# Second weights of passes 1 to 3 loaded into the first weights' buffer, and two pairs of first weights split on GpSimd

### Which function is being tuned?

```python
# attention with k and v mean-pooled by 8 along the sequence; B, H, S, D = 8, 8, 576, 64
k_p = k.reshape(B, H, Sp, pool, D).mean(axis=3)
v_p = v.reshape(B, H, Sp, pool, D).mean(axis=3)
attn = softmax(q @ k_p^T / sqrt(D));  x = attn @ v_p      # then x as (4608, 512)
# two feed-forward layers, d_model 512, d_ff 2048
h = x @ w_in;    g = h * sigmoid(h);                 x = g @ w_out
h = x @ w_in2;   g = h * clip(h + 3, 0, 6) / 6;      out = g @ w_out2
```

### Which lines change?

Second weights of passes 1 to 3 land in the four half slots of `w1_raw` in place of `y_stage`. Tiles 0 to 3 are requested at the end of the pass before, ahead of its last four stores in SyncE's order, once VectorE has split pairs 2 and 3 of the first weights; tiles 4 to 7 follow in the new pass's first step, as GpSimd frees the slots. Pairs 0 and 1 of the first weights are rounded at places 4 and 5 (before: U + 1 and U + 3) and split on GpSimd; pairs 2 and 3 are rounded at U + 12 and U + 16 and split on VectorE at U + 18 and U + 21 (before: U + 21 and U + 24 for both).

```diff
--- before.py
+++ after.py
@@ -118,7 +118,26 @@
 
 
 
-W1_AT = [U + 1, U + 3, U + 21, U + 24]
+
+W1_ROUND_AT = [4, 5, U + 12, U + 16]
+W1_SPLIT_AT = [U + 18, U + 21]
+
+
+def w1_splits(ps, p):
+
+    return 2 * max(p, 1) if ps == 0 else 6 + 4 * (ps - 1) + 2 * (p - 1)
+
+
+def w1_pool_splits(ps, p):
+
+    return 2 if ps == 0 else 4 * ps - 2 + 2 * (p + 1)
+
+
+def w2_landings(ps, f):
+
+    if ps == 0:
+        return f // 2 + 1
+    return (4 if f % 4 < 2 else 0) + 2 * (ps - 1) + f // 4 + 1
 
 
 def next_at(s):
@@ -230,7 +249,7 @@
         first_q_loaded = [sem(f"first_q_loaded{i}") for i in range(CT)]
         w1_first_loaded = [sem(f"w1_first_loaded{i}") for i in range(NPAIR)]
         w1_loaded = [sem(f"w1_loaded{i}") for i in range(2)]
-        w2_loaded = [sem(f"w2_loaded{i}") for i in range(2)]
+        w2_loaded = [sem(f"w2_loaded{i}") for i in range(4)]
         kv_loaded = [sem(f"kv_loaded{i}") for i in range(2)]
         q_loaded = [sem(f"q_loaded{i}") for i in range(2)]
         x_loaded = sem("x_loaded")
@@ -308,6 +327,13 @@
                 return w1_raw0[:, p], w1_sum0[:, p, 0:3]
             return w1_raw[:, p % 2], w1_sum[:, p % 2]
 
+        def w2_source(ps, f):
+
+            if ps == 0:
+                return y_stage[:, f % 2], w2_loaded[f % 2]
+            c = f % 4
+            return w1_raw[:, c // 2, c % 2 * 2:c % 2 * 2 + 2, :].rearrange("p a n -> p (a n)"), w2_loaded[c]
+
         def w1_blocks(raw):
 
             return raw[:, 0:2, 0:P], raw[:, 0:2, P:], raw[:, 2:4, 0:P], raw[:, 2:4, P:]
@@ -347,22 +373,25 @@
                     sp.dma_start(w1_raw0[:, p], src).then_inc(w1_first_loaded[p], 16)
                 else:
                     if p >= 2:
-                        sp.wait_ge(w1_split, 6 + (ps - 1) * 8 + 2 * (p - 1))
+                        sp.wait_ge(w1_split_pool, w1_pool_splits(ps, p - 2))
                     elif ps == 1:
                         sp.wait_ge(x_stored, 16 * (TILES - FIRST))
                         sp.wait_ge(kv_pooled, HEADS)
                     else:
-                        sp.wait_ge(w1_split, 6 + (ps - 1) * 8)
+                        sp.wait_ge(w2_split, ps * NF)
                     sp.dma_start(w1_raw[:, p % 2], src).then_inc(w1_loaded[p % 2], 16)
 
-            def load_w2(ps):
+            def load_w2(ps, f):
                 layer, row = ps // 2, ps % 2 * NF
-                for f in range(NF):
+                dst, landed = w2_source(ps, f)
+                if ps == 0:
                     if f >= 2:
-                        sp.wait_ge(w2_split, ps * NF + f - 1)
-                    elif ps:
-                        sp.wait_ge(y_stored[f], 16 * 2 * NB * ps)
-                    sp.dma_start(y_stage[:, f % 2], w_out_rows[layer][:, row + f, :]).then_inc(w2_loaded[f % 2], 16)
+                        sp.wait_ge(w2_split, f - 1)
+                elif f < 4:
+                    sp.wait_ge(w1_split, w1_splits(ps, 2 + f // 2))
+                else:
+                    sp.wait_ge(w2_split, ps * NF + f - 3)
+                sp.dma_start(dst, w_out_rows[layer][:, row + f, :]).then_inc(landed, 16)
 
             def load_x(s):
                 ps, blk = divmod(s, NB)
@@ -419,12 +448,14 @@
             for c in (2, 3):
                 sp.dma_start(x_rows[:, 0:2, c * P:(c + 1) * P], x_out[:, 2 * (c - 2):2 * (c - 1), :])\
                     .then_inc(x_first_stored, 16)
-            load_w2(0)
+            for f in range(NF):
+                load_w2(0, f)
 
             for s in range(STEPS):
                 ps, blk = divmod(s, NB)
                 if ps and blk == 0:
-                    load_w2(ps)
+                    for f in range(4, NF):
+                        load_w2(ps, f)
                 if ps % 2:
                     load_part(s)
                 if s < FREE:
@@ -438,6 +469,8 @@
                 if blk == NB - 1 and ps + 1 < PASSES:
                     load_w1(ps + 1, 2)
                     load_w1(ps + 1, 3)
+                    for f in range(4):
+                        load_w2(ps + 1, f)
                 for j in range(NK):
                     store_y(s, j)
                 if blk == NB - 2 and ps + 1 < PASSES:
@@ -483,10 +516,18 @@
                         pool.wait_ge(pv_done, b * CT)
                 nc.gpsimd.tensor_tensor(dst, src[:, :D], src[:, D:2 * D], ALU.add).then_inc(kv_pooled, 1)
 
+            def split_w1(ps, p):
+                raw, sums_ = w1_source(ps, p)
+                n = 2 * (ps * NPAIR + p)
+                pool.wait_ge(w1_rounded, n + 1)
+                nc.gpsimd.tensor_tensor(w1r_lo[:, p], raw, w1r_hi[:, p].bitcast(fp32), ALU.subtract).then_inc(w1_split_pool, 1)
+                pool.wait_ge(w1_rounded, n + 2)
+                nc.gpsimd.tensor_tensor(w1s_lo[:, p], sums_, w1s_hi[:, p].bitcast(fp32), ALU.subtract).then_inc(w1_split_pool, 1)
+
             def split_w2(ps):
                 for f in range(NF):
                     pool.wait_ge(w2_rounded, ps * NF + f + 1)
-                    nc.gpsimd.tensor_tensor(w2_lo[:, f], y_stage[:, f % 2], w2_hi[:, f].bitcast(fp32), ALU.subtract)\
+                    nc.gpsimd.tensor_tensor(w2_lo[:, f], w2_source(ps, f)[0], w2_hi[:, f].bitcast(fp32), ALU.subtract)\
                         .then_inc(w2_split, 1)
 
             nc.gpsimd.memset(ident[:], 0.0).then_inc(ident_ready, 1)
@@ -504,19 +545,19 @@
                     .then_inc(v_added, 1)
             sums(0, 0)
             sums(0, 1)
-            raw, sums_ = w1_source(0, 1)
-            pool.wait_ge(w1_rounded, 3)
-            nc.gpsimd.tensor_tensor(w1r_lo[:, 1], raw, w1r_hi[:, 1].bitcast(fp32), ALU.subtract).then_inc(w1_split_pool, 1)
-            pool.wait_ge(w1_rounded, 4)
-            nc.gpsimd.tensor_tensor(w1s_lo[:, 1], sums_, w1s_hi[:, 1].bitcast(fp32), ALU.subtract).then_inc(w1_split_pool, 1)
+            split_w1(0, 1)
             sums(0, 2)
             sums(0, 3)
             split_w2(0)
             for n in range(HEADS):
                 pool_head(n)
             for ps in range(1, PASSES):
-                for p in range(NPAIR):
-                    sums(ps, p)
+                sums(ps, 0)
+                sums(ps, 1)
+                split_w1(ps, 0)
+                split_w1(ps, 1)
+                sums(ps, 2)
+                sums(ps, 3)
                 if ps == 2:
                     nc.gpsimd.memset(three[:], 3.0).then_inc(three_ready, 1)
                 split_w2(ps)
@@ -550,12 +591,10 @@
                 ps, blk = divmod(s, NB)
                 n = s * NPAIR + p
                 if blk == 0:
-                    if ps == 0 and p == 1:
-                        pe.wait_ge(w1_split_pool, 2)
-                    elif ps == 0:
-                        pe.wait_ge(w1_split, 2 * max(p, 1))
+                    if p == 1 or ps and p == 0:
+                        pe.wait_ge(w1_split_pool, w1_pool_splits(ps, p))
                     else:
-                        pe.wait_ge(w1_split, 6 + (ps - 1) * 8 + 2 * p + 2)
+                        pe.wait_ge(w1_split, w1_splits(ps, p))
                 if p == 0:
                     pe.wait_ge(x_split, 4 * s + 2)
                 if n >= 2:
@@ -811,13 +850,14 @@
                 nc.scalar.activation(w1s_hi[:, p], sums_, ACT.Copy).then_inc(w1_rounded, 1)
 
             def round_w2(ps, f):
-                act.wait_ge(w2_loaded[f % 2], 16 * (ps * NF // 2 + f // 2 + 1))
+                src, landed = w2_source(ps, f)
+                act.wait_ge(landed, 16 * w2_landings(ps, f))
                 if ps:
                     act.wait_ge(acc_done, NK * NB * ps)
                 else:
                     act.wait_ge(v_added, 3)
                     act.wait_ge(k_next_summed, 1)
-                nc.scalar.activation(w2_hi[:, f], y_stage[:, f % 2], ACT.Copy).then_inc(w2_rounded, 1)
+                nc.scalar.activation(w2_hi[:, f], src, ACT.Copy).then_inc(w2_rounded, 1)
 
             def evacuate(s, j):
 
@@ -973,8 +1013,8 @@
                             relu_rest(s, p)
                     if blk == 0 and 1 <= place <= NF:
                         round_w2(ps, place - 1)
-                    if blk == NB - 1 and ps + 1 < PASSES and place in W1_AT:
-                        round_w1(ps + 1, W1_AT.index(place))
+                    if blk == NB - 1 and ps + 1 < PASSES and place in W1_ROUND_AT:
+                        round_w1(ps + 1, W1_ROUND_AT.index(place))
                     for j in range(NK):
                         if ps % 2 == 0 and place == evac_at(s, j):
                             evacuate(s, j)
@@ -1173,8 +1213,8 @@
                             split_g(s, 3)
                     if s == 0 and place == 1:
                         split_w1(0, 3)
-                    if blk == NB - 1 and ps + 1 < PASSES and place in W1_AT:
-                        split_w1(ps + 1, W1_AT.index(place))
+                    if blk == NB - 1 and ps + 1 < PASSES and place in W1_SPLIT_AT:
+                        split_w1(ps + 1, 2 + W1_SPLIT_AT.index(place))
```

### What does the profiler show before the change?

One profiled execution on the slowest core, in us unless ns is written; L12 is line 12 of the kernel. 1 busy time (PEld: TensorE's weight loads), 2 busy tenths in 40 slices (PEclk: granted clock), 3 DMA queues, 4 the chain that ended last, 5 costly groups with the idle time before them and its releaser, 6 DMA issues. The chain is left out here.

```text
span 1783.4 us, 27222 instructions
## 1 busy us (share of the span) xinstructions
PE 1703.2 (96%) x10992; PEld 1518.4 (85%) x10992; DVE 1041.1 (58%) x1578; ACT 728.3 (41%) x1180; POOL 307.3 (17%) x421
## 2 busy tenths in 40 slices
PE   5778999999999999999999999999999999999999
PEld 4668788788788989999999889999999899999998
DVE  6745565565465456555555765555555776666664
ACT  3544454454454443333333444433444533333332
POOL 3563254254220240000000320000001400000000
PEclk7889999999999999999999999999999999999999
DMA  7232243243221232222222231111112332212221
GB/s 172 75 106 82 82 112 89 81 118 97 81 84 45 95 119 71 72 83 81 86 95 90 75 107 48 48 48 48 48 48 71 92 122 71 71 71 71 77 78 60
DMA packets 130293, 145.95 MB, mean 82 GB/s; under 512 B 47992, under 2 KB 74872, under 8 KB 130168
## 3 DMA queue, kind: packets, MB, share of 16 engines
q1 hardware_dynamic: 80424, 128.08, 22.2%
q10 hardware_dynamic: 49744, 16.13, 3.6%
HBM read 96.99 MB, written 47.19 MB: 81 GB/s over the span
## 5 line engine op out<-in xcount | busy, mean ns | idle before, releaser
L992 DVE TENSOR_TENSOR x_sum<-xy,x_sum 128x256 f32<-128x256 f32 x144 | 60.7, 422 | 227.7 <-ACT x_sum L749 227.7
L1025 DVE TENSOR_TENSOR g_lo<-g_raw,g_hi 128x1024 fp32r<-128x1024 f32 x144 | 184.2, 1281 | 6.4 <-ACT g_raw L761 6.4
L531 PE MATMUL xy<-xr_hi,w1r_hi 128*128 128x256 f32 x576 | 167.8, 291 | 11.7 <-DVE x_sum L992 6.3
L749 ACT COPY x_sum<-xy 128x256 f32<-128x256 f32 x144 | 52.5, 366 | 299.7 <-PE xy L533 299.6
L605 PE MATMUL acc<-g_hi,w_hi 128*128 128x512 f32 x400 | 173.3, 433 | 0.0
L532 PE MATMUL xy<-xr_lo,w1r_hi 128*128 128x256 f32 x576 | 163.6, 284 | 0.0
L533 PE MATMUL xy<-xr_hi,w1r_lo 128*128 128x256 f32 x576 | 163.6, 284 | 0.0
L606 PE MATMUL acc<-g_lo,w_hi 128*128 128x512 f32 x400 | 162.1, 405 | 0.0
L607 PE MATMUL acc<-g_hi,w_lo 128*128 128x512 f32 x400 | 161.3, 403 | 0.0
L1016 DVE TENSOR_TENSOR g_raw<-zw,x_sum 128x512 f32<-128x512 f32 x144 | 99.2, 689 | 102.4 <-PE zw L533 102.4
L461 POOL TENSOR_TENSOR w_sum<-w_raw 128x256 f32<-128x256 f32 x16 | 17.2, 1074 | 771.4 <-DMA w_raw<-in_moe_w_in_dram 771.4
(11 more groups left out here) (184 smaller groups left out, 4851.8 us busy)
## 6 DMA issues: line engine op xcount, KB each, us to landing
partial<-y_stage SPq DMA_DIRECT2D x72, 256.0 KB, 2.0
y_part<-partial SPq DMA_DIRECT2D x18, 1024.0 KB, 5.9
x_raw<-first_layer_t SPq DMA_DIRECT2D x18, 1024.0 KB, 7.7
x_raw<-attended_t SPq DMA_DIRECT2D x10, 1024.0 KB, 8.1
first_layer_t<-y_stage SPq DMA_DIRECT2D x36, 256.0 KB, 2.0
out_dram<-y_stage SPq DMA_DIRECT2D x36, 256.0 KB, 2.0
w_raw<-in_moe_w_in_dram SPq DMA_DIRECT2D x16, 512.0 KB, 4.4
y_stage<-in_moe_w_out_dram SPq DMA_DIRECT2D x32, 256.0 KB, 2.6
```

What stands on the lines that cost most here:

```text
L531: nc.tensor.matmul(dst, s_hi[i], m_hi[i], start=first and i == 0, stop=False, skip_group_check=True)
L1025: nc.vector.tensor_tensor(g_lo[:, p], g_raw[:, p % 2], g_hi[:, p].bitcast(fp32), ALU.subtract)\
```

### How fast was the old version?

| what | value |
|---|---|
| median of 3 runs (lowest to highest) | 1788.66 us (1784.32 to 1789.85) |
| the profiled execution: its own time, its span | 1785.52 us, 1783.4 us |
| mean granted TensorE clock | 0.977 of full speed |
| PE busy | 1703.2 us (96%) |
| DVE, ACT, POOL busy | 1041.1, 728.3, 307.3 us |
| DVE L1025, split of `g`, 128x1024 | x144, mean 1281 ns |
| POOL L509 and L511, the split of one pair of first weights on GpSimd (pass 0 only) | 2698 ns and 2267 ns |
| POOL L489, split of one second-weight tile | x32, mean 1547 ns |
| second-weight tile, issue to landing | 256 KB, median 2.6 us |

### What did the forecast say?

TensorE, busy 96% of the span, was taken to bound the kernel. Of at most about 12 us recoverable (8.5 idle, 3.4 lower clock), 3.5 was taken off: 8.5 us gained, 1780 us predicted, range 1775 to 1788.

### Faster or slower?

The kernel needs nearly the same time, 0.46% less.

Over seven runs each, the changed kernel took 1778.02 us (1775.76 to 1782.49) against 1787.06 us (1784.32 to 1789.85) before: ratio 0.9954, 95% interval 0.9940 to 0.9967. By that ratio it is 8.2 us faster (interval 5.9 to 10.7 us; the two medians lie 9.0 us apart), and the forecast was 8.5 us. The profiled execution spans 1776.2 us, 7.2 us less than before.

What follows compares the result with a forecast made beforehand.

Steps and rivals of the forecast that it cites:

- The sum: Starts of later passes: 8.5 us idle plus 3.4 us lower clock, at most about 12; less 3.5, 8.5 us gained.
- Both waits should mostly go: Later passes' starts: ScalarE's waits for the first second-weight tile (up to 7.1 us) and GpSimd's sums (4.12 us) mostly vanish.
- 4 x 256 KB of loads just before the last stores may keep some 1 us of idle at each start: SyncE's queue before later passes: added second-weight loads may keep some 1 us idle per start, within 3 to 4 us taken off.
- GpSimd's splits as a cost: Splits of about 5 us a pair beside VectorE's chunk chain; VectorE's split 1.75 us against 1.28; within 3 to 4 us off.
- The strongest way to the other side: GpSimd's 30 us of splits slow VectorE, costing 9 us; stuck stores keep old idle; about 1794 us; slower given 0.05.

Runs made afterwards that it cites:

- the version with later rounding: The first-weight part alone, with pairs 0 and 1 rounded at places 5 and 6 in place of 4 and 5; ratio 0.9962 (0.9949 to 0.9975).

### Why was the prediction right, and what it had in the wrong place?

**The main cause.** The kernel became 8.2 us faster because the last pair of first weights is fetched, summed and rounded before the last evacuations of a pass, no longer among them. Before, ScalarE waited 4.12 us for the sums of that pair. In passes 0 and 2 the evacuations were queued behind it on ScalarE; in pass 1 they were queued on VectorE behind splits that waited for that rounding. TensorE then waited for the chain behind the evacuations: 1.70, 0.95 and 2.54 us in the first b chunk of the three later passes. With the first-weight part alone (new places, pairs 0 and 1 split on GpSimd, second weights landing in `y_stage` as before) the kernel is 10.9 us faster (ratio 0.9939), so that part carries the whole gain. Within it, GpSimd's splits are what does it: they free the weight buffer 7 to 8 us earlier, measured against the work around them (at the first start at 610.1 us, before at 617.0). With the same places and the splits back on VectorE at U + 1 and U + 3 the kernel was as slow as before (ratio 1.0005) and the wait of 4.12 us was back. That it is the buffer freed early and not the work taken off VectorE is read from these waits. A run that separates the two was not made, nor one with VectorE's splits at an earlier place.

**The sum: right to 1.5 us.** The prediction took 12 us as the most that could come back (8.5 us of idle time and 3.4 us of lower clock at the starts), kept 3 to 4 us as lost, and said 8.5 us. The idle time before was in fact 8.97 us: the window read for the second start began inside its first wait. In the trace the idle time at the starts fell by 5.1 us (8.97 to 3.85), the two windows with a granted clock of 0.96 are at 1.00 (3.4 us), and 1.5 us of new idle time appeared in the last step of pass 2: 7.0 us, of 7.2 us of span. So 5.35 us stayed lost, not 3.5. That the measured ratio came within 0.3 us of the forecast is partly luck, for its interval runs from 5.9 to 10.7 us.

**"Both waits should mostly go": right, but by one of the two parts.** The prediction named the wait for the first second-weight tile (up to 7.1 us) and the wait for the sums (4.12 us) as two causes, and gave each to its own part of the change. Both fall by the first-weight part: with it alone, the wait for the second-weight tile at the second start was 1.59 us, since the stores that had to leave the buffer were earlier. The second-weight part adds nothing to it. In three measurements the whole change gave 0.9954, 0.9959 and 0.9956, and without the second-weight part two gave 0.9939 and 0.9938: that part costs about 3 us. Alone, as written, it makes the kernel 6.8 us slower (1.0038); with its loads behind the first two stores it makes it 3.4 us faster (0.9981), a gain that overlaps with the other part's.

**"4 x 256 KB of loads just before the last stores may keep some 1 us of idle at each start": right in kind, at one start of three.** The third evacuation's wait for a store rose from 1.64 to 4.47 us at the first start (nothing lost) and to 5.80 us at the third (1.57 us of TensorE). The prediction saw the loads' share of the queue only. Part of the wait is order: the loads wait for VectorE's split of pair 3 and the stores stand behind them; the first store ahead of the third start was issued some 2 us after its evacuation. With the loads behind two stores the wait was 1.63 us and that idle time went, yet the time did not fall (0.9956): in that execution the clock fell after another wait, and five rounds show no gain. What the prediction did not see is a second cost of early tiles: GpSimd splits two of them in a row, and VectorE's split of `g` beside it took 1.97 us against 1.22, with TensorE waiting 0.8 us at the second and at the third start.

**GpSimd's splits as a cost: right in kind, and the wrong sign overall.** The prediction listed them among the additions and put 1.75 us against 1.28 for VectorE's split beside a busy GpSimd. The real slowdown is larger, up to 3.25 us against 1.22. It costs TensorE something only in pass 2, where the split of `g` precedes the chain of a b chunk: 1.5 us. Behind it stand 1.0 us of slower split (2.21 against 1.22) and a 0.67 us wait for a ScalarE copy queued after the moved rounding. But the same splits are the means of the gain, which the prediction did not see: it asked what GpSimd's work delays, not which buffer it frees and when the loads behind that can start.

**The strongest way to the other side** (9 us lost to slowed VectorE work in 30 us of GpSimd's splits) did not come: 1.5 us was lost, not 9. In passes 0 and 1 the same split of `g` took 3.25 us and TensorE did not wait.

**What stays open.** Removing the 1.5 us did not make the kernel faster. With the two splits held apart it went, and 1.3 us appeared at each of two later starts (ratio 0.9939, as without). And when a wait of 1.5 to 2.4 us is followed by the lower clock, and when not, these traces don't settle.

### What carries over to other kernels?

When a loader's buffer is freed by an engine that reaches that work late in its program order, a slower engine that is idle now can be worth more than a faster one that comes to it later: follow the chain from "buffer free" to the first operation that others queue behind. A prefetch put ahead of ready stores in an in-order queue must have its own wait fulfilled by then, or the stores wait as well. And a transfer made earlier also starts the work behind it earlier, which can then run into something else (here two waits of 0.8 us). Time each part of a two-part change alone: here one part gives more than the whole, and that version (ratio 0.9939) is the one to keep.

### What did the runs show of the hardware?

A VectorE subtraction with both inputs in SBUF (the core's on-chip memory) and a GpSimd one slow each other down, by times that fit one blocking the other rather than both sharing. In the version with later rounding GpSimd's split ran from 1362.83 to 1365.24 us; VectorE's split started at 1363.08 and ended at 1366.32, 1.1 us after GpSimd's end, where alone it takes 1.22 us. GpSimd's next operation, queued from 1365.20, took 2.80 us where it took 1.86 us with VectorE held apart. The pattern repeats in the changed kernel: GpSimd's splits of two second-weight tiles ended at 1028.85 us, and VectorE's split, started at 1027.96, ended 1.1 us after that. VectorE's operations with an input in PSUM (where TensorE's results land), as the one at 1027.29 us, kept their 0.42 us beside GpSimd's work. The Trainium skill, SBUF — State Buffer, section Who interferes with whom, says that a VectorE instruction with two SBUF inputs contends with a GpSimd instruction that reads SBUF, under an exclusive lock; the traces agree, by these numbers.

TensorE's granted clock reacted to short waits: before, it was 0.96 over the 42 us at the second and third start, after waits of 0.95 and 2.65 us and of 2.54 us, and 1.00 at the first start with one wait of 1.70 us. In other versions it fell after waits of 1.73 us (loads behind two stores) and 1.69 us (second-weight part alone, so ordered), and stayed at 2.4 GHz after one of 1.59 us and, with the splits on VectorE, after one of 2.36 us. After waits of 1.93 us it fell in one version and not in another. So no length that decides it can be read from these traces. An idle microsecond saved at such a place can be worth more than one.
